# Split feed-forward weights of 13 of 16 steps made in round 0 and kept in SBUF, with one ring of raw chunks

## The diff under test

In round 0 all 24 steps load and split their weights, as before. The halves of the last 13 feed-forward steps are written to a tile of their own, `kept`, and stay there; in rounds 1 to 7 only the 8 expert steps and the first 3 feed-forward steps are loaded and split (`streamed`). All raw chunks, of both layers, pass through one ring of three slots, loaded in the order in which they are split. The three operations of softplus and the sum after them work in place in a ring of three buffers, where there were two buffers of three parts. Gathered tokens and finished outputs share one tile, `rows_io`.

```diff
@@ moe_plan
-            if ahead_first(i) and s + AHEAD < total:
+            if ahead_first(i) and streamed(s + AHEAD):
                 plan += [("split", s + AHEAD, 0), ("split", s + AHEAD, 1)]
-            if i < FE and i + X_RING < FE:
-                plan.append(("load", s + X_RING))
...
-            late = i >= FE and not ahead_first(i) and s + AHEAD < total
+            late = i >= FE and not ahead_first(i) and streamed(s + AHEAD)
...
-        if more and i == listed:
-            for x in range(X_RING):
-                plan.append(("load", s - i + per_round + x))
@@ buffers
-        mlp_raw = sbuf(ctx, "mlp_raw", [P, FM, WCH])
...
+        KEPT = 13
+        w_raw = sbuf(ctx, "w_raw", [P, X_RING, WCH])
+        kept = sbuf(ctx, "kept", [P, KEPT, 4, BANK], F32R)
...
-        xg = sbuf(ctx, "xg", [P, TJ, D])
+        rows_io = sbuf(ctx, "rows_io", [P, TJ, D])
...
-        soft = sbuf(ctx, "soft", [P, 2, 3, CAP])
-        o_sb = sbuf(ctx, "o_sb", [P, TJ, D])
+        soft = sbuf(ctx, "soft", [P, SOFT_RING, CAP])
...
+        def streamed(s):
+            return s < total and (s < per_round or s % per_round < per_ring)
...
+        def weights(s, layer):
+            i = s % per_round
+            if i >= per_ring:
+                return kept[:, i - per_ring, 2 * layer, :], kept[:, i - per_ring, 2 * layer + 1, :]
...
+        def io_free(w, r, j):
+            if r < E - 1:
+                w.wait_ge(tokens_turned, (r + 2) * KD)
+            else:
+                w.wait_ge(st_out[j], 16 * r)
@@ SyncE
-            for n in range(FM):
-                e.dma_start(mlp_raw[:, n, :], w_mlp[n]).then_inc(ld_mlp[n], 16)
...
+            for n, s in enumerate(stream_order):
...
+                    w.wait_ge(wb_split, n - X_RING + 1)
+                src = w_expert[reg[r], i] if i < FE else w_mlp[i - FE]
+                e.dma_start(w_raw[:, n % X_RING, :], src).then_inc(ld_raw[n % X_RING], 16)
@@ ScalarE
-                    q, m = soft[:, s % 2], r * FM + i - FE
-                    w.wait_ge(a_ready, s - 1)
-                    e.activation(q[:, 0, :], o, ACT.Abs).then_inc(soft_act, 1)
+                    q, m = soft[:, s % SOFT_RING, :], r * FM + i - FE
+                    w.wait_ge(a_ready, s - SOFT_RING + 1)
+                    e.activation(q, o, ACT.Abs).then_inc(soft_act, 1)
@@ GpSimd, gather of the next tokens
                 for j in range(TJ):
+                    if r > 1:
+                        w.wait_ge(st_out[j], 16 * (r - 1))
                     e.indirect_dma_start(
-                        out=xg[:, j, :], out_offset=None, in_=x_rows[:, :],
+                        out=rows_io[:, j, :], out_offset=None, in_=x_rows[:, :],
```

More of the change, by code:

```diff
@@ L63, in tables, with moe_plan @@
         f(np.concatenate(list(small.values()), 1)), at
-def moe_plan(E, FE, FM, KD, LAG, AHEAD, X_RING):
+def moe_plan(E, FE, FM, KD, LAG, AHEAD, X_RING, streamed):
     per_round, total = FE + FM, E * (FE + FM)
@@ L179, in build @@
         st_rows = [sem(f"st_rows{i}") for i in range(3)]
-        ld_mlp = [sem(f"ld_mlp{i}") for i in range(FM)]
-        ld_exp = [sem(f"ld_exp{i}") for i in range(3)]
+        ld_raw = [sem(f"ld_raw{i}") for i in range(3)]
         ld_tok = [sem(f"ld_tokens{j}") for j in range(TJ)]
@@ L298, in build @@
         ones_f = sbuf(ctx, "ones_f", [P, NT])
-        WA_RING, WB_RING, A_RING, X_RING = 3, 5, 3, 3
-        exp_raw = sbuf(ctx, "exp_raw", [P, X_RING, WCH])
+        WA_RING, WB_RING, A_RING, X_RING, SOFT_RING = 3, 5, 3, 3, 3
+        KEPT = 13
+        w_raw = sbuf(ctx, "w_raw", [P, X_RING, WCH])
+        kept = sbuf(ctx, "kept", [P, KEPT, 4, BANK], F32R)
         wa_hi = sbuf(ctx, "wa_hi", [P, WA_RING, BANK], F32R)
@@ L326, in build @@
         total = E * per_round
-        plan = moe_plan(E, FE, FM, KD, LAG, AHEAD, X_RING)
+        per_ring = per_round - KEPT
+        def streamed(s):
+            return s < total and (s < per_round or s % per_round < per_ring)
+        plan = moe_plan(E, FE, FM, KD, LAG, AHEAD, X_RING, streamed)
         def states_upto(n):
@@ L414, in work_bank, with ring_turn, ring_step, split_count @@
             return WORK + work_user[user] % N_WORK
-        def raw_chunk(s):
+        stream_order = [s for s in range(total) if streamed(s)]
+        stream_at = {s: n for n, s in enumerate(stream_order)}
+        def ring_turn(s):
             r, i = divmod(s, per_round)
-            return exp_raw[:, (r * FE + i) % X_RING, :] if i < FE else mlp_raw[:, i - FE, :]
+            return r * per_ring + i
+        def ring_step(turn):
+            r, i = divmod(turn, per_ring)
+            return r * per_round + i
+        def split_count(s):
+            return stream_at[s if streamed(s) else s % per_round] + 1
+        def weights(s, layer):
+            i = s % per_round
+            if i >= per_ring:
+                return kept[:, i - per_ring, 2 * layer, :], kept[:, i - per_ring, 2 * layer + 1, :]
+            if layer == 0:
+                return wa_hi[:, ring_turn(s) % WA_RING, :], wa_lo[:, ring_turn(s) % WA_RING, :]
+            return wb_hi[:, ring_turn(s) % WB_RING, :], wb_lo[:, ring_turn(s) % WB_RING, :]
+        def raw_half(s, layer):
+            return w_raw[:, stream_at[s] % X_RING, layer * BANK:(layer + 1) * BANK]
+        def io_free(w, r, j):
[3 more added lines that the diff above has]
+                w.wait_ge(st_out[j], 16 * r)
         def sync_program(e):
@@ L461, in sync_program @@
                     e.dma_start(gate_cols[:].rearrange("p e d -> p (e d)"), gate_c.partition_broadcast(P)).then_inc(ld_gate, 16)
-            for n in range(FM):
-                e.dma_start(mlp_raw[:, n, :], w_mlp[n]).then_inc(ld_mlp[n], 16)
             reg = {}
-            def load_expert(s):
+            for n, s in enumerate(stream_order):
                 r, i = divmod(s, per_round)
-                n = r * FE + i
                 if i == 0:
@@ L627, in turn_tokens @@
                         work_free(w, ("turn", r, k))
-                    mm = e.transpose(psum[:, b, j * P:(j + 1) * P], xg[:, j, k * P:(k + 1) * P], ident)
+                    mm = e.transpose(psum[:, b, j * P:(j + 1) * P], rows_io[:, j, k * P:(k + 1) * P], ident)
                     if j == TJ - 1:
@@ L638, in first_layer @@
                 r, i = divmod(s, per_round)
-                o, g = psum[:, work_bank(("step", s)), 0:CAP], s % WA_RING
+                o, (wh, wl) = psum[:, work_bank(("step", s)), 0:CAP], weights(s, 0)
                 xh, xl = (xT_hi, xT_lo) if i < FE else (mT_hi, mT_lo)
-                w.wait_ge(wa_split, s + 1)
+                w.wait_ge(wa_split, split_count(s))
                 work_free(w, ("step", s))
@@ L645, in first_layer @@
                     c = slice(k * P, (k + 1) * P)
-                    mm = three(o, wa_hi[:, g, c], wa_lo[:, g, c], xh[:, k, :], xl[:, k, :], k == 0, k == KD - 1)
+                    mm = three(o, wh[:, c], wl[:, c], xh[:, k, :], xl[:, k, :], k == 0, k == KD - 1)
                 if half == 1:
@@ L651, in expert_out @@
                 r, i = divmod(s, per_round)
-                g, a, c = s % WB_RING, s % A_RING, slice(d * P, (d + 1) * P)
+                (wh, wl), a, c = weights(s, 1), s % A_RING, slice(d * P, (d + 1) * P)
                 w.wait_ge(a_ready, s + 1)
-                w.wait_ge(wb_split, s + 1)
+                w.wait_ge(wb_split, split_count(s))
                 if i == 0:
@@ L664, in expert_out @@
                         w.wait_ge(out_by_act, 2 * (r - 1) + (1 if d == 0 else 2))
-                return three(psum[:, ACC + d, 0:CAP], wb_hi[:, g, c], wb_lo[:, g, c], a_hi[:, a, :], a_lo[:, a, :],
+                return three(psum[:, ACC + d, 0:CAP], wh[:, c], wl[:, c], a_hi[:, a, :], a_lo[:, a, :],
                              i == 0, i == FE - 1)
@@ L669, in mlp_out @@
                 r, i = divmod(s, per_round)
-                g, a = s % WB_RING, s % A_RING
+                (wh, wl), a = weights(s, 1), s % A_RING
                 w.wait_ge(a_ready, s + 1)
-                w.wait_ge(wb_split, s + 1)
+                w.wait_ge(wb_split, split_count(s))
                 for j in range(TJ):
@@ L676, in mlp_out @@
                         w.wait_ge(mT_ready, r * KD + j + 1)
-                    mm = three(psum[:, ACC + j, :], a_hi[:, a, t], a_lo[:, a, t], wb_hi[:, g, :], wb_lo[:, g, :],
+                    mm = three(psum[:, ACC + j, :], a_hi[:, a, t], a_lo[:, a, t], wh, wl,
                                i == FE, i == per_round - 1)
@@ L760, in split @@
             def split(s, layer):
-                r, i = divmod(s, per_round)
+                n = stream_at[s]
                 w.wait_ge(logits_done, 1)
-                if i < FE:
-                    n = r * FE + i
-                    w.wait_ge(ld_exp[n % X_RING], 16 * (n // X_RING + 1))
-                else:
[L767 to L776, removed]
+                w.wait_ge(ld_raw[n % X_RING], 16 * (n // X_RING + 1))
+                high = weights(s, layer)[0]
```

(55 more changed lines are left out.)

## The program it belongs to

```python
state = gamma * state + k_t (outer) v_t ;  y_t = scale * q_t @ state      # D = 512 in all heads
logits = x @ w_gate                                  # 3072 x 8; (token, expert) pairs taken in falling order,
for e in range(8):                                   # each token once, each expert 384 times
    h = np.maximum(x[mask_e] @ w1[e], 0.0)           # 512 -> 1024
    out[mask_e] = h @ w2[e]                          # 1024 -> 512
h = out @ w_in                                       # 512 -> 2048
g = np.maximum(h, 0.0) + np.log1p(np.exp(-np.abs(h)))
result = g @ w_out                                   # 2048 -> 512
```

## Where the time went without the edit

| | before |
|---|---|
| median of 3 runs (range) | 1176.13 us (1175.83 to 1180.55) |
| profiled execution: own time, span | 1172.4 us, 1170.6 us |
| busy: PE, VectorE, ScalarE, GpSimd | 1026.6, 859.5, 594.1, 657.9 us |
| granted clock, mean of the execution | 0.935 |
| granted clock, 470 to 590 us (routing in the steps) | 0.95 |
| granted clock, 1055 to 1171 us (no routing) | 0.98 |
| chain that ended last, by engine | PE 46%, VectorE 38%, GpSimd 7%, ScalarE 4% |
| feed-forward chunks loaded, issue to landing | 16, 10.3 us (median) |
| expert chunks loaded, issue to landing | 64, 3.6 us (median) |

### One profiled run, no edit

One profiled execution on the slowest core, in us unless ns is written; L12 is line 12 of the kernel. 1 busy time (PEld: TensorE's weight loads), 2 busy tenths in 40 slices (PEclk: granted clock), 3 DMA queues, 4 the chain that ended last, 5 costly groups with the idle time before them and its releaser, 6 DMA issues.

```text
span 1170.6 us, 17272 instructions
## 1 busy us (share of the span) xinstructions
PE 1026.6 (88%) x6057; PEld 928.7 (79%) x6057; DVE 859.5 (73%) x2332; ACT 594.1 (51%) x1207; POOL 657.9 (56%) x531
## 2 busy tenths in 40 slices
PE   8999527988888978998888888897898989989997
PEld 8999426977788867977787778886797779979996
DVE  2999787799877978699778978799769842463342
ACT  2555202365535643466426643575346544765574
POOL 3999306454654555465635565455545565767573
PEclk9999657999989988999989988998999989999999
DMA  9888624001310122002300121002300132003000
GB/s 362 287 281 269 271 86 129 1 1 55 99 46 1 55 63 82 1 1 81 107 12 1 55 82 63 1 19 81 99 1 1 63 118 73 1 27 117 2 1 27
DMA packets 27254, 91.31 MB, mean 78 GB/s; under 512 B 3616, under 2 KB 3744, under 8 KB 27040
## 3 DMA queue, kind: packets, MB, share of 16 engines
q1 hardware_dynamic: 23328, 77.62, 19.4%
q0 software_dynamic: 3840, 12.59, 3.3%
HBM read 77.61 MB, written 12.58 MB: 77 GB/s over the span
## 4 chain that ended last, share of the span: by engine, by line
PE 46%; DVE 38%; POOL 7%; ACT 4%; issue 3%; DMA 1%; SPq 0%; POOLq 0%; DVEq 0%
PE psum L633 15%; PE psum L634 14%; PE psum L635 14%; DVE hits L905 6%; DVE base L912 4%; POOL product L1171 4%; DVE one_lane L1065 4%; DVE cand L932 4%; DVE soft L1108 3%; DVE tally L909 3%; DVE a_lo L1100 3%; POOL kdec L1161 1%; POOL qdec L1157 1%; ACT soft L799 1%; ACT soft L801 1%
## 5 line engine op out<-in xcount | busy, mean ns | idle before, releaser
L1179 POOL TENSOR_TENSOR wa_lo<-mlp_raw,wa_hi 128x512 fp32r<-128x512 f32 x128 | 165.9, 1296 | 222.4 <-ACT wa_hi L772 222.3
L1183 POOL TENSOR_TENSOR wb_lo<-mlp_raw,wb_hi 128x512 fp32r<-128x512 f32 x128 | 173.1, 1353 | 79.1 <-ACT wb_hi L776 78.5
L633 PE MATMUL psum<-mT_hi,wa_hi 128*128 128x384 f32 x512 | 185.5, 362 | 15.7 <-DVE soft L1108 15.7
L635 PE MATMUL psum<-mT_hi,wa_lo 128*128 128x384 f32 x512 | 179.2, 350 | 0.0
L634 PE MATMUL psum<-mT_lo,wa_hi 128*128 128x384 f32 x512 | 179.1, 350 | 0.0
L633 PE MATMUL psum<-wb_hi,a_hi 128*128 128x512 f32 x384 | 152.7, 398 | 10.8 <-DVE a_lo L1100 10.8
L634 PE MATMUL psum<-wb_lo,a_hi 128*128 128x512 f32 x384 | 153.3, 399 | 0.0
L635 PE MATMUL psum<-wb_hi,a_lo 128*128 128x512 f32 x384 | 153.2, 399 | 0.0
L1108 DVE SCALAR_TENSOR_TENSOR soft<-psum,soft 128x384 f32<-128x384 f32 x128 | 70.8, 553 | 99.4 <-ACT soft L801 99.0
L807 ACT CAST a_hi<-soft 128x384 fp32r<-128x384 f32 x128 | 65.7, 513 | 149.0 <-DVE soft L1108 144.9
L1179 POOL TENSOR_TENSOR wa_lo<-exp_raw,wa_hi 128x512 fp32r<-128x512 f32 x64 | 85.4, 1335 | 64.1 <-ACT wa_hi L772 63.9
(11 more groups left out here) (144 smaller groups left out, 2404.5 us busy)
## 6 DMA issues: line engine op xcount, KB each, us to landing
exp_raw<-w_expert SPq DMA_DIRECT2D x64, 512.0 KB, 3.6
chunk<-qkv SPq DMA_DIRECT2D x48, 512.0 KB, 6.1
mlp_raw<-w_mlp SPq DMA_DIRECT2D x16, 512.0 KB, 10.3
x_rows<-row SPq DMA_DIRECT2D x24, 256.0 KB, 3.1
gate_cols<-gate_c SPq DMA_DIRECT2D x1, 2048.0 KB, 16.5
qtab<-c_qtab SPq DMA_DIRECT2D x5, 256.0 KB, 9.7
mask<-c_mask SPq DMA_DIRECT2D x1, 512.0 KB, 5.3
xg<-x_rows,tok POOLq DMA_INDIRECT x24, 3.6
```

The source lines that it names most:

```text
L633: e.matmul(o, lh, rh, start=start, stop=False, skip_group_check=True)
L635: return e.matmul(o, ll, rh, start=False, stop=stop, skip_group_check=True)
L1179: e.tensor_tensor(wa_lo[:, s % WA_RING, :], half, wa_hi[:, s % WA_RING, :].bitcast(F32), ALU.subtract).then_inc(wa_split, 1)
L1183: e.tensor_tensor(wb_lo[:, s % WB_RING, :], half, wb_hi[:, s % WB_RING, :].bitcast(F32), ALU.subtract).then_inc(wb_split, 1)
```

## A guess before measuring

TensorE was taken to set the pace from about 200 us on, losing waits for VectorE. Some 35 us of those waits and 10 us of clock, together 45 us, were to go, giving 1132 us (1105 to 1162).

## Timing with the edit

Change in run time: -7.1%.

The changed kernel takes 1092.51 us (median of 4 runs, 1089.34 to 1094.48) against 1175.98 us before (4 runs): a ratio of 0.9292 with a 95% interval of 0.9239 to 0.9344, so 83 us less.

What follows compares the result with a forecast made beforehand.

Steps and rivals of the forecast that it cites:

- What bounds the rounds: From about 200 us on: TensorE sets the pace and loses waits for VectorE, 62 us together; GpSimd's splits lie beside the path.
- GpSimd's time: Splits of 91 feed-forward steps left out: 241 us less work for GpSimd, from 658 to near 420 us.
- the idle time: TensorE's waits for tally, softplus and a_lo, 240 to 1171 us: half to two thirds of 62 us saved, some 35 us.
- the clock: TensorE's granted clock, 0.95 routed against 0.98 unrouted: half of that 3% over 700 us of rounds gives 10 us more.
- The routing also runs beside the splits that stay: Rounds 1 to 7: splits shrink by 13 of 24, but routing also runs in steps still split, so only part is saved.
- The rival, loads and buffer that hold TensorE, 1195 us: Round 0 and each round's start: splits hold TensorE 1.5 us a step, search stays bound, about 1195 us; slower given 0.06.
- Waits for one subtraction: VectorE's [128, 3] operations in the search: 0.16 us with GpSimd quiet, 0.81 or 0.75 us beside one of its subtractions.

## Afterwards

### Why the prediction was right about the cause and wrong about its size

Forecast were 1132 us (1105 to 1162), measured 1092.51 us. The main cause of the measured outcome: before the change GpSimd's subtractions of the feed-forward weights, repeated in every round, held up VectorE's operations on SBUF, above all those of the threshold search, so VectorE took 520.7 us for what it does in 409.7 us after the change (rounds 1 to 5). TensorE, which takes its part of the search in a fixed order, stood still and then ran on at a lower clock. Rounds 1 to 5 took 638.0 us before and 561.5 us after, 76.5 of the 77.9 us between the two spans. With GpSimd's work alone put back into the changed kernel the time was 1183.35 us, where 1174.01 us was measured for the kernel before beside it; with ScalarE's alone put back it was 1091.85 us; with neither (both on 16 of 512 columns), but all the old places and waits, 1090.46 us.

- **What bounds the rounds.** The prediction named TensorE as the pace, its waits for VectorE as the loss, and GpSimd beside the path. That held. With all of GpSimd's subtractions in rounds 1 to 7 cut to 16 of 512 columns, TensorE had no wait left in them and a routed round took 104.8 us.
- **GpSimd's time.** Forecast near 420 us, measured 421.2 us.
- **First mis-sized term: the idle time, "half to two thirds of the 62 us, some 35 us".** The step that failed is the 62 us of waits that the share was taken of. The share was right and the 62 us too small. The three waits that were summed (tally, softplus, the feed-forward layer's a_lo) fell from 62.3 to 29.2 us, by 33.1 us, 53%. But the same view and stretch had other waits, and these were left out: for the slots of the routing (8.9 us), the gathered tokens (7.6 us), the expert layer's a_lo (6.7 us) and one more (1.0 us), 24.2 us together. They fell to 4.5 us, so 19.7 us of the gain were never in the sum. One of them shows the mechanism best: TensorE stood twice for 3.3 us for the expert layer's a_lo, which came late because it stood in VectorE's order behind a held operation of 6.83 us. In all, TensorE's waits from 240 us on fell from 86.5 to 33.7 us, by 52.8 us; in rounds 1 to 5 by 49.7 us, from 72.0 to 22.3 us.
- **Second mis-sized term: the clock, "half of that 3% ... 10 us".** Measured: TensorE's busy time in rounds 1 to 5 fell by 26.9 us of 566.0 us, 4.8%, for the same matmuls. The reference level of 0.98 was read from a stretch from 1055 to 1171 us that also held the end of the kernel, where TensorE is idle (0.80 in the last 7.8 us). Rounds 6 and 7 had 1.00 (958.87 to 1162.80 us), against 0.93 to 0.95 in the five routed ones. The gap to close was 5 to 7% and not 3%, and more than half of it closed. The link is direct in the trace: after a wait of 3.34 us TensorE ran on at 0.50 (1.2 GHz) for about 6 us, so a wait that goes takes a slow stretch with it. Together 35 + 10 us were forecast, and in rounds 1 to 5 49.7 + 26.9 us came.
- **The comparison that was not made.** The trace of before had the size in it. Laid between the stores at the ends of rounds, the routed rounds took 126 to 129 us and the unrouted last one 95.99 us. Part of the difference is work of TensorE's own. Round 6, with a short routing and nearly as many matmuls as the routed rounds (568 against 583 to 585), was busy for 103.72 us at a clock of 1.00. Five such rounds are 119 us shorter than the 638.0 us of the routed ones, so about 119 us stood to be lost there and not 62 us (114 us by the 104.8 us measured later).
- **The routing also runs beside the splits that stay.** Right: at the start of a round an operation that takes 0.22 us alone still takes 5.09 us in the changed kernel. Cutting those subtractions to 16 columns too brought 1092.51 down to 1046.81 us; 37.6 us of it are in rounds 1 to 7. And the loss grows faster than GpSimd's work: with GpSimd at half width in the kept steps it was 31% of that at full width. So about half of GpSimd's time in rounds 1 to 5 went (68 to 35 us a round) and two thirds of the loss (114 to 37.5 us).
- **The rival, loads and buffer that hold TensorE, 1195 us.** It did not come. From the first load of an expert chunk to the first store of outputs the changed kernel took 150.3 us and the kernel before 149.9 us; the gathered tokens cost TensorE 0.4 us after 240 us, and 7.6 us before. The kernel with all split work put back, but ring, softplus and shared buffer as changed, took 1177.45 us, 1.0018 of the kernel before (0.9986 to 1.0049).

Which operations of VectorE are held can be read from their durations in the kernel before (minimum, median and maximum in ns). `base` and `cand` make the next three thresholds of the search, `hits` compares the keys with them, `tally` and `top` sum and judge the counts, and a_lo is the low half of an activation. Held were these, which read one tensor in SBUF and write SBUF, or read two tensors in SBUF:

```profile
L912 DVE TENSOR_SCALAR base<-small,thr x98: 219/223/6834, 134.5 to 902.9; 128x3 f32<-128x3 f32 x98
L932 DVE SCALAR_TENSOR_TENSOR cand<-thr,base x98: 161/382/4571, 135.8 to 904.4; 128x3 f32<-128x3 f32 x98
L905 DVE TENSOR_SCALAR hits<-key,cand x294: 254/267/1392, 136.0 to 905.3; 128x192 bf16<-128x192 uint16 x147
L1100 DVE TENSOR_TENSOR a_lo<-soft,a_hi x128: 542/551/5967, 235.3 to 1159.9; 128x384 fp32r<-128x384 f32 x128
```

Never held were those with an input tensor in PSUM, the reductions, and the comparison that also sums its three elements (an operation that took only its scalar from PSUM and two tensors from SBUF, L1045, was held once, 1165 against 248 ns):

```profile
L1097 DVE SCALAR_TENSOR_TENSOR a_lo<-psum,a_hi x64: 543/549/558, 192.3 to 1090.8; 128x384 fp32r<-128x384 f32 x64
L909 DVE TENSOR_REDUCE tally<-hits x96: 752/753/757, 182.7 to 906.6; 128x24 bf16<-128x576 bf16 x96
L928 DVE TENSOR_SCALAR_CACHE_REDUCE top<-top x112: 155/156/160, 135.6 to 908.4; 128x3 f32<-128x3 f32 x112
```

The a_lo of the expert layer, which reads PSUM, varies by 15 ns over the whole kernel; the a_lo of the feed-forward layer, which reads two tensors in SBUF and is as large, goes from 542 to 5967 ns. The Trainium skill, page "SBUF — State Buffer", section "SBUF: two separate sides", says that VectorE and GpSimd share one pair of ports under an exclusive lock, wanted by VectorE's operations in a two-port mode or, against an operation of GpSimd that reads SBUF, with two inputs in SBUF, and that the loser is blocked for the whole instruction. The trace agrees as far as these lines go: those with two inputs in SBUF are held (a_lo up to 5967 ns), those with an input tensor in PSUM are not (558 ns at most). The trace adds that the loser can be passed over several times in a row (6.83 us, five subtractions). Which mode `base` and `hits` ran in, the trace does not say. The runs show that GpSimd's work holds VectorE's; that it is a lock on a port is the page's explanation, and no run here isolated it.

### What to carry to other kernels

Before sizing a wait, cut the trace at the same event in every round and compare a round with the suspected work to one without it: the difference in length holds idle time and lowered clock at once. When waits are summed, take all of them, also those for operations that only stand in a queue behind a slow one. An engine that is nowhere in the waits can still set the time by stretching another engine's short operations on SBUF; a large gap between the median and the longest duration of one small instruction is the sign. Where such a subtraction or copy is the same every round, keep its result. Where it isn't, spreading the operations out, so that they do not run back to back, may help; no run here tried that.

### What the runs showed of the hardware

- One operation of VectorE on [128, 3] elements lasted 5.25 and 6.83 us beside four and five back-to-back subtractions of GpSimd of 1.3 us each: it did not get its turn between two of them. Its median is 0.22 us. The one of 6.83 us began 0.59 us before the first subtraction, while GpSimd issued a store of outputs (0.97 us), so that issue held it too. Waits for one subtraction were expected, several lost turns in a row were not.
- The loss grows faster than GpSimd's busy time: with its operations in the 91 kept steps of rounds 1 to 7 put back, it was 28.5 us for 256 columns and 92.9 us for 512, against 16.
- After TensorE had stood for 3.34 us its granted clock was 0.50 (1.2 GHz) from 458.2 to about 464 us, and a matmul started every 0.32 us instead of every 0.17 us. Round 6 before, with 4.2 us of idle time in waits of at most 1.5 us, kept 1.00.
- Casts of ScalarE cost nothing that can be measured: 13 x 7 pairs of 128x512 more left the time at 1091.85 us against 1090.46 us without them. With GpSimd's full work, taking ScalarE's casts down to 16 columns left the kernel no faster (1183.35 us against 1177.45 us); other operations of VectorE were held (`base` less, a_lo and `hits` more, on average). Why that came out slightly slower stays open.
